# Windowed keys loaded ready for one score matmul per tile, and the low parts of later phases moved from VectorE to GpSimd

### What is the reference?

```python
# attention: B=2, H=8, S=768, D=64; window 16, blocks of 32 (24 blocks)
k_sum = k.reshape(B, H, nb, block, D).max(axis=3)
v_sum = v.reshape(B, H, nb, block, D).mean(axis=3)
scores_l = scale * q @ k.T, kept where |i - j| < 16
scores_s = scale * q @ k_sum.T + log(32)
a = softmax(concat[scores_l, scores_s]);  x = a @ concat[v, v_sum]      # 1536 x 512
# MoE: p = domain_probs / sum
for e in range(4):
    out += p[:, e:e+1] * (maximum(x @ w1[e], 0) @ w2[e])                # 512 -> 1024 -> 512
# second layer
h = out @ w_in                                                          # 512 -> 2048
return (h * sigmoid(1.702 * h)) @ w_out                                 # 2048 -> 512
```

### What was edited?

The host now lays the keys out as windows (12 tiles of 96 keys and 24 free columns), which are loaded whole; GpSimd spreads the 24 maxima into the free columns of every tile, and the scores of a tile are one matmul over 120 columns where they were two (96 and 24). Keys of a unit grow from 384 KB to 720 KB. In phases 1 to 3 all low parts are made on GpSimd, spread with the sums over four steps (the last three of a phase and the first of the next). Ahead of step 0 VectorE makes unit 4's value sums and key maxima first, and then the remaining low parts and sums. The sum for C22 is written to a PSUM bank and no longer to SBUF. Some buffers move to make room.

```diff
-MADE = (0, 1, 2, 3, 6, 4, 5)
 MADE_0 = (0, 2, 1, 3, 4, 6, 5)
+MADE = (0, 1, 2, 6, 3, 4, 5)
+POOL_LOW, DVE_LOW = MADE_0[:2], MADE_0[2:]
...
-            k_raw[i] = sb(stack, f"k_raw{i}", [P, SEQ + 2 * WINDOW])
+            k_win[i] = sb(stack, f"k_win{i}", [P, TILES, KEYS])
...
-            return next(((ph + 1, g - LAST[ph] + 2) for ph in range(3) if 0 <= LAST[ph] - g < 3), (None, None))
+            return next(((ph + 1, g - LAST[ph] + 2) for ph in range(3) if -1 <= LAST[ph] - g < 3), (None, None))
...
             def load_value_columns(u):
-                n, before = loads_of(u)
-                wait_count(sp, vsum_done, before + 1)
+                if u >= KT:
+                    sp.wait_ge(vsum_done, u)
...
# GpSimd
+            def spread_key_maxima(u):
+                pool.wait_ge(kmax_done, u + 1)
+                nc.gpsimd.tensor_copy(k_win[at_set(u)][:, :, KW:KEYS],
+                                      k_max[:, u % 2, :].unsqueeze(1).broadcast_to([P, TILES, NBLK])
+                                      ).then_inc(kwin_done, 1)
...
+            def low_moved(ph, i):
+                pool.wait_ge(xhi_done, high_parts(ph, i))
+                hi, lo = moved(ph, i)
+                nc.gpsimd.tensor_tensor(lo, moved_source(ph, i), hi.bitcast(F32), ALU.subtract).then_inc(xlo_pool, 1)
...
-            sum_first(3)
-            low_moved(4)
+            spread_key_maxima(KT)
             low_down(0)
             for g in range(STEPS):
                 ph, part = preparing(g)
+                if part == 3:
+                    low_moved(ph, 4)
+                    low_moved(ph, 5)
                 if g + 1 < STEPS:
                     sum_weights(g + 1)
                     low_raw(g + 1)
...
                 if part == 0:
                     sum_moved(ph, 1)
                 if part == 1:
+                    sum_moved(ph, 2)
+                if part == 2:
+                    low_moved(ph, 3)
                     sum_moved(ph, 3)
                 if g + 1 < STEPS:
                     low_sums(g + 1)
...
                 if part == 0:
-                    sum_moved(ph, 2)
+                    low_moved(ph, 0)
                 if part == 1:
+                    low_moved(ph, 2)
+                if part == 2:
                     sum_moved(ph, 4)
                 if g + 1 < STEPS:
                     low_down(g + 1)
+                if part == 0:
+                    low_moved(ph, 1)
+                if part == 1:
+                    low_moved(ph, 6)
+                for u in unit_after(g, 1):
+                    spread_key_maxima(u)
...
# ScalarE, in a step
-                if part is not None:
-                    high_moved(ph, (0, 3, 4)[part])
+                if part == 0:
+                    high_moved(ph, 0)
+                if part == 1:
+                    high_moved(ph, 2)
+                if part == 2:
+                    high_moved(ph, 3)
                 keep(g, 2)
...
-                if part is not None:
-                    high_moved(ph, (1, 6, 5)[part])
+                if part == 0:
+                    high_moved(ph, 1)
+                if part == 1:
+                    high_moved(ph, 6)
+                if part == 2:
+                    high_moved(ph, 4)
...
                 high_hidden(g, "C12")
-                if part == 0:
-                    high_moved(ph, 2)
+                if part == 2:
+                    high_moved(ph, 5)
...
# VectorE
-                nc.vector.tensor_tensor(snap[:, 2, :], ps_z, snap[:, 2, :], ALU.add).then_inc(c_done, 1)
+                nc.vector.tensor_tensor(ps_y, ps_z, snap[:, 2, :], ALU.add).then_inc(c_done, 1)
...
-            low_moved(0, 1)
-            sum_first(2)
-            low_moved(0, 3)
-            low_moved(0, 6)
-            sum_first(4)
-            low_moved(0, 5)
             value_sums(KT)
             key_maxima(KT)
+            low_moved(1)
+            sum_first(2)
+            sum_first(3)
+            low_moved(3)
+            low_moved(4)
+            sum_first(4)
+            low_moved(6)
+            low_moved(5)
 
             for g in range(STEPS):
...
-                if part is not None:
-                    low_moved(ph, (0, 3, 4)[part])
                 add_c22(g)
...
-                if part is not None:
-                    low_moved(ph, (1, 6, 5)[part])
                 add_c12(g)
...
-                if part == 0:
-                    low_moved(ph, 2)
...
# TensorE
-                    pe.wait_ge(kmax_done, u + 1)
+                    pe.wait_ge(kwin_done, u + 1)
...
                 for t in range(GT):
-                    at = s_bank(k)[:, t * KEYS:(t + 1) * KEYS]
-                    query = q_bd[at_set(u)][:, t0 + t, :]
-                    nc.tensor.matmul(at[:, 0:KW], query, k_raw[at_set(u)][:, QT * (t0 + t):QT * (t0 + t) + KW],
-                                     start=True, stop=True)
-                    last = nc.tensor.matmul(at[:, KW:KEYS], query, k_max[:, u % 2, :], start=True, stop=True)
+                    last = nc.tensor.matmul(s_bank(k)[:, t * KEYS:(t + 1) * KEYS], q_bd[at_set(u)][:, t0 + t, :],
+                                            k_win[at_set(u)][:, t0 + t, :], start=True, stop=True)
```

More of the change, by code:

```diff
@@ L92, in constants, with attention_moe_ffn @@
     return c
-def attention_moe_ffn(nc, consts, q_t, k_t, v_t, v_w, probs, weights, p_rows, out):
+def attention_moe_ffn(nc, consts, q_t, k_w, v_t, v_w, probs, weights, p_rows, out):
     ctx = ExitStack()
@@ L108, in input_set @@
             q_bd[i] = sb(stack, f"q_bd{i}", [P, TILES, P])
-            k_raw[i] = sb(stack, f"k_raw{i}", [P, SEQ + 2 * WINDOW])
+            k_win[i] = sb(stack, f"k_win{i}", [P, TILES, KEYS])
             v_win[i] = sb(stack, f"v_win{i}", [KEYS, TILES, P])
-            v_cols[i] = sb(stack, f"v_cols{i}", [P, SEQ])
-        q_bd, k_raw, v_win, v_cols = ([None] * SETS for _ in range(4))
-        masked, prob = [None] * 2, [None] * 3
+        q_bd, k_win, v_win, v_cols = ([None] * SETS for _ in range(4))
+        masked, prob, prob_t = [None] * 2, [None] * 3, [None] * 2
         xa = [sb(ctx, f"xa{b}", [P, KT, SEQ]) for b in range(BATCH)]
@@ L125, in attention_moe_ffn @@
         xb_first = moved_blocks(ctx, "xb_first", 4)
+        t_early = xa[1][:, 0:2, :].rearrange("p k (c n) -> p k c n", n=HALF)
+        v_cols[1:3] = [xa[1][:, 2 + i, :] for i in range(2)]
         with ExitStack() as early:
@@ L133, in attention_moe_ffn @@
             prob[1:] = [sb(early, f"prob{i}", [P, GT, KEYS]) for i in (1, 2)]
-            t_early = sb(early, "t_early", [P, 2, 2, HALF])
+            prob_t[1] = sb(early, "prob_t1", [KEYS, GT * P])
+            v_cols[3] = sb(early, "v_cols3", [P, SEQ])
         xb_last = moved_blocks(ctx, "xb_last", 3)
@@ L144, in attention_moe_ffn @@
                 input_set(att, i)
+            v_cols[0] = sb(att, "v_cols0", [P, SEQ])
             cst = sb(att, "cst", [P, C_ALL])
@@ L154, in attention_moe_ffn @@
             row_inv = sb(att, "row_inv", [P, 2, GT])
-            prob_t = sb(att, "prob_t", [KEYS, 2, GT * P])
+            prob_t[0] = sb(att, "prob_t0", [KEYS, GT * P])
             dp = sb(att, "dp", [P, TOK // P, EXPERTS])
@@ L169, in attention_moe_ffn @@
         q_zeroed_low = sem("q_zeroed_low")
-        k_padded = sem("k_padded")
         k_in = [sem(f"k_in{s}") for s in range(SETS)]
@@ L175, in attention_moe_ffn @@
         kmax_done = sem("kmax_done")
+        kwin_done = sem("kwin_done")
         scores_done = sem("scores_done")
@@ L255, in loads_of, with values_at @@
             return 2 + (u - KT) // 2, (u - KT if u < KT + 2 else u - 2)
+        def values_at(u):
+            return u if u < KT else 0
         def masked_of(k):
@@ L262, in prob_of, with prob_t_of @@
             return prob[k % 3 if k < B_GROUPS else 0]
+        def prob_t_of(k):
+            return prob_t[k % 2 if k < B_GROUPS else 0]
         def s_bank(k):
@@ L314, in low_parts @@
         def low_parts(ph, i):
-            return len(DVE_LOW) + NP * (ph - 1) + MADE.index(i) + 1 if ph else DVE_LOW.index(i) + 1
+            return len(POOL_LOW) + NP * (ph - 1) + MADE.index(i) + 1 if ph else \
+                (POOL_LOW if i in POOL_LOW else DVE_LOW).index(i) + 1
         def x_ready(eng, ph):
@@ L345, in hidden @@
             return {"C11": ps_y, "C22": ps_y, "C12": ps_z}.get(c, ps_x(g))
-        def ungated(g, c):
-            return snap[:, 2, :] if c == "C22" else hidden(g, c)
         @block.sync
@@ L355, in load_keys @@
                 wait_count(sp, scores_done, GROUPS * (before + 1))
-                sp.dma_start(k_raw[at_set(u)][:, WINDOW:WINDOW + SEQ], k_t[u, :, :]).then_inc(k_in[at_set(u)], 16)
+                sp.dma_start(k_win[at_set(u)][:], k_w[u, :, :, :]).then_inc(k_in[at_set(u)], 16)
             def load_queries(u):
@@ L415, in _ @@
             for u in (KT, KT + 1):
-                load_value_columns(u)
                 load_keys(u)
                 load_queries(u)
+                load_value_columns(u)
```

(81 more changed lines are left out.)

8 lines of the change are left out of this document (1 added, 7 removed).

### What did one profiled run look like?

How to read it: one execution, slowest core, us unless ns; L and a number is a source line. 1 busy time by engine, 2 the same in 40 slices (tenths; PEclk the granted TensorE clock), 3 DMA queues, 4 the chain that set the end, 5 groups by cost and what they waited for, 6 DMA issues and landing times.

```text
span 930.2 us, 14231 instructions
## 1 busy us (share of the span) xinstructions
PE 874.4 (94%) x5200; PEld 855.7 (92%) x5200; DVE 570.2 (61%) x1212; ACT 401.9 (43%) x861; POOL 531.9 (57%) x401
## 2 busy tenths in 40 slices
PE   6994999999999998899999999988999978899998
PEld 5984899999999998899999999978999978899998
DVE  3435566655755576766666666666666666656665
ACT  2344544444444343443434343334545444455552
POOL 2265665655565575657574747655657654565650
PEclk9997999999999998999999999999999989999999
DMA  9960214232112111212121312111212111141201
GB/s 214 230 152 13 79 46 122 89 120 68 63 62 76 63 49 45 105 47 91 63 91 46 109 46 91 46 46 46 91 47 91 46 46 45 52 153 49 89 0 69
DMA packets 26422, 72.00 MB, mean 77 GB/s; under 512 B 14704, under 2 KB 15856, under 8 KB 20208
## 3 DMA queue, kind: packets, MB, share of 16 engines
q1 hardware_dynamic: 26352, 71.08, 24.0%
HBM read 67.91 MB, written 3.17 MB: 76 GB/s over the span
## 4 chain that ended last, share of the span: by engine, by line
PE 84%; DVE 6%; issue 5%; ACT 3%; DMA 1%; SPq 0%; POOL 0%; ACTq 0%; DVEq 0%
PE bank L1011 25%; PE bank L1012 24%; PE bank L1013 24%; PE bank L965 4%; PE bank L967 2%; PE bank L1003 2%; PE bank L977 2%; DVE bank L856 1%; DVE xb_other_lo L815 1%; ACT wd_hi L632 1%; DMA k_raw<-k_t 1%; ACT xb_other_hi L648 1%; DVE xa L825 1%; DVE h_lo L867 1%; DVE bank L843 1%
## 5 line engine op out<-in xcount | busy, mean ns | idle before, releaser
L825 DVE TENSOR_TENSOR xa<-bank,xa 128x384 f32<-128x384 f32 x352 | 195.4, 556 | 217.2 <-PE bank L1013 213.6
L1011 PE MATMUL bank<-h_hi,wd_hi 128*128 128x384 f32 x768 | 259.2, 337 | 3.0 <-issue 1.8
L1013 PE MATMUL bank<-h_lo,wd_hi 128*128 128x384 f32 x768 | 258.5, 337 | 0.0
L1012 PE MATMUL bank<-h_hi,wd_lo 128*128 128x384 f32 x768 | 258.3, 336 | 0.0
L498 POOL TENSOR_TENSOR wd_lo<-stage,wd_hi 128x1024 fp32r<-128x1024 f32 x48 | 114.9, 2393 | 205.5 <-ACT wd_hi L632 205.5
L671 ACT ACTIVATE h_hi<-bank 128x384 fp32r<-128x384 f32 x192 | 94.4, 493 | 268.8 <-DVE bank L856 221.2
L1011 PEld LDWEIGHTS bank<-h_hi,wd_hi 128*128 128x128 f32 x768 | 145.9, 190 | 5.0 <-issue 5.0
L1012 PEld LDWEIGHTS bank<-h_hi,wd_lo 128*128 128x128 f32 x768 | 145.6, 190 | 0.0
L1013 PEld LDWEIGHTS bank<-h_lo,wd_hi 128*128 128x128 f32 x768 | 145.4, 189 | 0.0
L1011 PE MATMUL bank<-xb_other_hi,wu_hi 128*128 128x384 f32 x336 | 113.9, 339 | 11.7 <-DVE h_lo L867 11.4
L486 POOL TENSOR_TENSOR wu_lo<-stage,wu_hi 128x1024 fp32r<-128x1024 f32 x48 | 114.9, 2393 | 7.2 <-ACT wu_hi L620 7.2
(11 more groups left out here) (89 smaller groups left out, 1482.9 us busy)
## 6 DMA issues: line engine op xcount, KB each, us to landing
stage<-weights SPq DMA_DIRECT2D x48, 1024.0 KB, 4.8
v_win<-v_w SPq DMA_DIRECT2D x8, 576.0 KB, 10.0
k_raw<-k_t SPq DMA_DIRECT2D x8, 384.0 KB, 8.9
q_bd<-q_t SPq DMA_DIRECT2D x16, 192.0 KB, 8.8
v_cols<-v_t SPq DMA_DIRECT2D x8, 384.0 KB, 8.0
p_bc<-p_rows SPq DMA_DIRECT2D x8, 384.0 KB, 4.9
out<-xa SPq DMA_DIRECT2D x4, 384.0 KB, 7.6
out<-xa SPq DMA_DIRECT2D x8, 192.0 KB, 2.2
```

The source lines that it names most:

```text
L825: nc.vector.tensor_tensor(at, y_bank(g, t), at, ALU.add).then_inc(y_taken, 1)
L1011: nc.tensor.matmul(dst, w_h, a_h, start=first, stop=False, skip_group_check=True)
L1012: nc.tensor.matmul(dst, w_l, a_h, start=False, stop=False, skip_group_check=True)
L1013: return nc.tensor.matmul(dst, w_h, a_l, start=False, stop=last, skip_group_check=True)
```

### How long did it take before?

| | us |
|---|---|
| median of three runs (lowest, highest) | 933.28 (930.96, 933.72) |
| profiled execution, own time | 932.08 |
| its span | 930.2 |
| busy: TensorE / VectorE / GpSimd / ScalarE | 874.4 / 570.2 / 531.9 / 401.9 |
| stretch 500 to 600: TensorE / VectorE / GpSimd / ScalarE | 100.0 / 62.0 / 63.4 / 40.6 |
| stretch 600 to 700: TensorE / VectorE / GpSimd / ScalarE | 91.3 / 67.7 / 59.0 / 44.7 |
| share of TensorE in the chain that ended last | 84% |

### What did the forecast say?

TensorE was taken to set the time nearly everywhere, idle or slowed at the start, ahead of step 0 and at the phase changes. Gains 13 + 6 - 2.5 + 10 + 28 = 54.5 us gave 879 us, range 866 to 898.

### Did it help?

Faster: a run takes 6.2% less time than it did.

The changed kernel takes 875.1 us (873.6 to 877.1, four runs) against 932.85 us; the ratio is 0.9385, 95% interval 0.9361 to 0.9409. The forecast was 879 us in 866 to 898.

The account below looks back on a forecast made before the run.

Parts of the forecast that it names:

- Scores: One 120-column matmul per tile saves 0.27 us x 48 tiles = 13 us in the prologue, 0.13 x 48 = 6 in steps.
- The start: Before the first scores: keys nearly twice as large and a GpSimd copy cost about 2.5 us.
- Key maxima first: Ahead of step 0: scores waited 10.4 us for unit 4's key maxima behind VectorE's low parts; about 10 us go.
- Changes of phase: At three phase changes, 27 us waiting for VectorE's h_lo plus some 13 of lower clock, 40 in all; gain counted 28.
- The loss that stays: At phase changes: GpSimd nearly full, two low parts precede the weight sums ScalarE waits for; 12 us of loss left.
- The forecast's way to a slower kernel: GpSimd behind in all 12 preparing steps, each losing 6 us or more, prologue bound by loads; about 940 us; slower 0.03.

### Why was the prediction right in its total, and which of its terms were wrong?

The forecast was a gain of 54.5 us, to 879; measured was a gain of 57.7, to 875.1 (0.9385, 0.9361 to 0.9409). The main cause has two parts. Merging the score matmuls is worth 25 us: with two matmuls per tile again the kernel took 900.6 us. The new handling of the moved blocks' low parts at the changes of phase is worth 18 us (with VectorE making them in the old order again, 893.5 us). All in all the changes of phase lose 26 us less in the traces, the place of the C22 sum included.

- **Scores, forecast 13 us in the prologue and 6 in the steps: the right mechanism, too small (16.8 and 10.0).** The step that failed was the price of the longer matmul, taken by columns from the difference of the 96- and 24-column ones, which gave a saving of 0.27 us per tile in the prologue and 0.13 in a step. In a step four tiles took 4 x 0.445 us before. A step with attention became 0.92 us shorter (18.70 to 17.78), which leaves some 0.22 per tile: half the matmuls, half the time, at these widths. So the saving is some 0.23 per tile and not 0.13. The weight loads of the kernel before show it: each line is two loads of one matmul, of 96, 24, 96 and 24 columns, first in a step and then in the prologue.

```profile
126.20 0.30 PEld L965 LDWEIGHTS bank<-k_raw,q_bd 128*128 128x128 f32 x2
126.42 0.30 PEld L967 LDWEIGHTS bank<-k_max,q_bd 128*128 128x128 f32 x2
...
49.03 0.55 PEld L965 LDWEIGHTS bank<-k_raw,q_bd 128*128 128x128 f32 x2
49.46 0.55 PEld L967 LDWEIGHTS bank<-k_max,q_bd 128*128 128x128 f32 x2
```

  The pairs start evenly, 0.22 us apart in a step and 0.43 in the prologue, whatever the columns. The Trainium skill, page "TensorE: Matmul & The Clock Gate", section "LDWEIGHTS (loading the stationary operand)", puts a weight load at its columns divided by 1.2, in ns; an estimate by it, for the two instructions that an fp32 score matmul is in the trace, is 2 x 107 = 213 ns for one matmul and 427 for two. By that rule, the trace agrees in the steps (220 and 445 ns); in the prologue a pair took 430 ns, twice as much. That it is the load, and not some other fixed cost of an instruction, was not parted; that it is not the columns is shown.
- **The prologue became 16.8 us shorter, not 13, and its limit moved.** With two score matmuls again it took 70.0 us from the first scores to the first product, against 53.4 in the changed kernel and 70.1 before, so nothing else in the change shortened it. The first eight tiles of scores took 7.0 us before and 3.7 in the changed kernel; at that rate 48 tiles would give 20 us (an estimate). The whole stretch from the first scores to the first product, before and in the changed kernel:

```profile
7.27:77.41 70.14, 66.79 (x440) 60.33 (x440) 27.52 (x140) 29.64 (x119) 30.10 (x25) 0.99 0.78 178
```
```profile
9.27:62.62 53.35, 37.77 (x345) 31.66 (x345) 33.08 (x142) 28.97 (x119) 31.35 (x29) 0.79 1.02 242
```

  TensorE's busy time fell by 29.0 us, and its waits grew from 3.4 to 15.6: 8.1 for GpSimd's normalizing, 6.0 for VectorE's value sums and 1.4 for its score maxima. From 40 to 60 us GpSimd is the full engine:

```profile
40.00:60.00 20.00, 13.08 (x148) 10.43 (x147) 13.92 (x50) 13.72 (x52) 19.48 (x17) 0.84 0.92 233
```

  The columns are the length, TensorE, weight loads, VectorE, ScalarE and GpSimd busy, then granted clock, DMA share and GB/s. A first limit that moves away shows the second, and the forecast assumed TensorE to the end of the prologue.
- **The start, forecast 2.5 us later: 2.0 in the profiled execution**, but executions of kernels with the same start had their first scores at 7.2 to 8.6 us, against 7.3 before, so the larger load's price lies between nothing and 2 us.
- **Key maxima first, forecast 10 us: wrong.** The step that failed was to count the gap in front of the scores as time of its own. With the maxima put last again the gap came back with 8.5 us and the time was 876.4 us, no longer than the changed kernel's within the intervals (0.9395 against 0.9385). The order of the maxima is worth nothing measurable: without the gap TensorE runs on to the next product and waits there 3.7 and 4.6 us for snapshots (copies of a product out of its bank) that ScalarE makes late. From the first product to step 1 only 3.9 us were gained. They are there too (24.5 or 24.6 us in place of 28.4) with two score matmuls, with the maxima last, and with VectorE making the later phases' low parts in the old order (23.5 with the C22 sum back in SBUF too), so they come from none of these. What they come from was not isolated; in the traces VectorE's low parts ahead of step 0 take 0.96 us each where two of them took 1.9 before, beside GpSimd's.
- **Changes of phase, forecast 28 of 40 us: right in size (26.2 of 44.8), wrong in the share of the engine.** The step that failed was to give the gain to VectorE being rid of the low parts. With VectorE making them all in the new order over four steps, the kernel took 880.3 us and lost 24.4 us at the changes, where VectorE in the old order over three lost 40.6. So 16 us come from the new spread and order, and 6 more from the move to GpSimd on top of it, those nearly all at the third change (13.4 to 7.4 us); at the second GpSimd is 1 us worse. GpSimd in the old order was not tried, so what the engine alone is worth there stays open. Another 5 come from the place of the C22 sum, measured beside the old order: with it back in SBUF that kernel took 900.8 us in place of 893.5. Why the spread works shows at the first change. Three low parts in the first step made it 21.1 us long, two made it 18.9. The third one also left TensorE waiting 2.5 us for the hidden values in place of 0.3 as the second step began, and that step took 21.4 us at a granted clock of 0.84, against 17.4 us at 1.00, with two low parts in it in both.
- **The loss that stays, forecast 12 us: 18.6, by the mechanism forecast.** In the first step of a phase two low parts go before the weight sums. The timelines of GpSimd, then ScalarE, at the first change:

```profile
349.88 3.64 POOL L527 TENSOR_TENSOR xb_other_lo<-t_late,xb_other_hi 128x768 fp32r<-128x768 f32 x2
353.48 0.73 POOL L490 TENSOR_TENSOR w_sum<-stage 128x256 f32<-128x256 f32 x1
354.29 0.73 POOL L492 TENSOR_TENSOR stage<-stage 128x256 f32<-128x256 f32 x1
```
```profile
355.05 1.06 ACT L644 ACTIVATE wu_hi<-stage 128x1024 fp32r<-128x1024 f32 x1 [5.78 <-POOL stage L492]
356.01 0.47 ACT L695 ACTIVATE h_hi<-bank 128x384 fp32r<-128x384 f32 x1
356.38 0.48 ACT L679 ACTIVATE snap<-bank 128x384 f32<-128x384 f32 x1
```

  ScalarE stands 5.8 us for the weight sums, the hidden block and the snapshot stand behind it in its order, and TensorE waits 2.1 us for that snapshot; at the second change it waits 4.7 us. There ScalarE also loads a function table (1.28 us) and makes the first sigmoid ahead of that snapshot, which the forecast did not name. At the third change it waits 3.5 us. With two short ones these waits are 11.9 of the 18.6 us, and in the three steps that hold the long ones the granted clock was 0.91 to 0.92. Whether the weight sums first would save this was not tried.

The total came out close by luck, because the errors cancelled: 8 us too little for the scores, 6 us too much ahead of step 0. The forecast's way to a slower kernel, about 940 us, was also summed wrong: 60 us more loss at the changes on top of 879 is 939, and a prologue without its 13 us makes it 952. Nothing of it came: the preparing steps ahead of the last one took 15.6 to 17.4 us.

### What carries over to other kernels?

Price a short fp32 matmul (here up to 120 columns) by the number of matmuls and their weight loads and not by its columns, and join matmuls with the same stationary operand where the moving operands can be made to lie side by side. When a helper's extra work stretches the steps of a pipeline, first spread it and its order over more steps, and only then ask which engine should do it; here the spread gave 16 us and the engine, on top of it, 6. A gap in front of one instruction is worth its length only if nothing behind it waits for the same late engines: follow their order to the next wait before counting it.

### What did the runs show of the hardware that was not expected?

- In the prologue of the kernel before, and of the one with two score matmuls again, TensorE ran at about half the rate of the steps (0.855 us per tile of scores against 0.445) although the profile shows a granted clock of 1.00 there. With the merged matmul a part of the prologue ran at the full rate: 98 instructions from 36 to 44 us, against 49 before, at a granted clock of 0.96. Four tiles of its scores took 2.06 us at 32.23 us, where the granted clock was 0.50, and 1.05 us at the full rate; its first eight tiles took 3.72 us, the slower rate, at a granted clock shown as 1.00. So in the prologue the distance between matmuls, not the granted clock, told the rate. Why the slower rate held on from 16.7 to 72.0 us in the kernel before, in a TensorE that was busy all the time (55.32 of 55.32 us), stays open.
- Two engines that are each slowed by the other: one GpSimd operation of 128x256 took 0.72 us alone and 1.3 to 1.45 us beside VectorE operations with two SBUF operands, and those took 1.45 in place of 1.0 us.
